# TensorE's order in attention slots: transposes ahead of the value burst, or behind it

## The diff under test

In each attention slot, TensorE's transposes move behind the value burst and the bit product. Nothing else is altered.

```diff
                 score_unit(pair, h, n, i, SLOTS * pair + s, not begun and s < 2)
-                if begun or s >= LAG_T:
-                    for j in two:
-                        transpose_half(pair, s, j, not begun and s == LAG_T)
                 if begun and i % BURST == BURST - 1:
                     attend(pair, s)
                 if i == 1 and not (last and n == 1):
                     sum_bits(h + 1, 1 - n, pair + n, begun >= 2 or (begun == 1 and n == 1))
+                if begun or s >= LAG_T:
+                    for j in two:
+                        transpose_half(pair, s, j, not begun and s == LAG_T)
```

## The program it belongs to

```python
q_bits = (einsum('bhsd,dk->bhsk', q, proj) > 0)      # q, k, v: 2 x 8 heads x 768 x 64; proj: 64 x 6
k_bits = (einsum('bhsd,dk->bhsk', k, proj) > 0)
mask = q_bucket[:, :, :, None] == k_bucket[:, :, None, :]
scores = where(mask, scale * matmul(q, k.transpose(0, 1, 3, 2)), -1e9)
scores = scores - max(scores, axis=-1, keepdims=True)
attn = exp(scores)
attn = attn / (sum(attn, axis=-1, keepdims=True) + 1e-09)
attn_out = matmul(attn, v)
...
h = maximum(maximum(x @ w1, x @ w2), x @ w3) @ w_out  # 1536 tokens, 512 -> 768 -> 512
...
out = g(h @ w_in) @ w_out                             # 512 -> 2048 -> 512
```

## Baseline

| | |
|---|---|
| median of 3 runs | 738.65 us (737.91 to 738.67) |
| the profiled execution | 737.58 us, span 735.8 us |
| busy: TensorE (PE), its weight loads (PEld) | 709.6 us (96%), 608.1 us (83%) |
| busy: VectorE (DVE), ScalarE (ACT), GpSimd (POOL) | 427.1 us (58%), 328.1 us (45%), 399.7 us (54%) |
| 69.6 to 216.0 us, all in attention (146.4 us): PE, DVE, ACT, POOL busy | 142.45, 122.99, 116.45, 115.61 us |
| granted TensorE clock in that stretch | 1.00 |

### Profiler output for the unedited kernel

How to read it: one execution, slowest core, us unless ns; L and a number is a source line. 1 busy time by engine, 2 the same in 40 slices (tenths; PEclk the granted TensorE clock), 3 DMA queues, 4 the chain that set the end, 5 groups by cost and what they waited for, 6 DMA issues and landing times.

```text
span 735.8 us, 12356 instructions
## 1 busy us (share of the span) xinstructions
PE 709.6 (96%) x3924; PEld 608.1 (83%) x3924; DVE 427.1 (58%) x663; ACT 328.1 (45%) x634; POOL 399.7 (54%) x471
## 2 busy tenths in 40 slices
PE   7799999999999999999999999989999999999997
PEld 4566666666666599999999999969999999999996
DVE  5787888888887344522355556563452235555554
ACT  4677778787877411111334343421111123333433
POOL 4767878878777723424645445372251464454531
PEclk9899999999999999999999999999999999999999
DMA  7325334433422211102211221231201222111202
GB/s 227 92 81 144 106 88 111 148 91 88 122 75 99 71 59 53 35 29 79 70 60 57 60 83 57 100 113 63 81 21 43 67 62 77 57 57 64 79 14 86
DMA packets 25114, 58.31 MB, mean 79 GB/s; under 512 B 3476, under 2 KB 5524, under 8 KB 25096
## 3 DMA queue, kind: packets, MB, share of 16 engines
q1 hardware_dynamic: 23368, 54.94, 24.6%
q10 hardware_dynamic: 1728, 3.15, 1.1%
HBM read 51.43 MB, written 3.15 MB: 74 GB/s over the span
## 4 chain that ended last, share of the span: by engine, by line
PE 61%; DVE 22%; issue 8%; ACT 7%; POOL 1%; DVEq 0%; ACTq 0%; POOLq 0%
PE bank L864 15%; PE bank L866 15%; PE bank L865 15%; DVE work_c L750 6%; PE bank L803 6%; PE bank L789 4%; DVE minus_max L671 4%; DVE pt L648 3%; DVE row_alone L657 3%; PE bank L820 3%; DVE work_a L747 3%; ACT work_a L588 3%; ACT g_high L473 2%; PE bank L823 2%; DVE k_mask L638 2%
## 5 line engine op out<-in xcount | busy, mean ns | idle before, releaser
L343 POOL TENSOR_TENSOR gate_cell<-identity 1x1 f32<-1x1 f32 x151 | 28.9, 192 | 272.7 <-PE bank L866 251.2
L750 DVE TENSOR_TENSOR work_c<-work_a,work_b 128x384 f32<-128x384 f32 x64 | 83.8, 1309 | 73.8 <-ACT work_a L588 73.8
L671 DVE TENSOR_REDUCE minus_max<-bank 128x1 f32<-128x768 f32 x96 | 91.3, 953 | 37.1 <-PE bank L823 36.6
L504 ACT ACTIVATE weights<-bank,minus_max 128x768 f32<-128x768 f32 x96 | 86.6, 902 | 37.1 <-DVE minus_max L671 34.2
L436 POOL TENSOR_TENSOR ring_low<-ring_raw,ring_high 128x512 fp32r<-128x512 f32 (+2 forms) x52 | 99.3, 1909 | 4.3
L864 PE MATMUL bank<-x_high,ring_high 128*128 x288 | 96.3, 334 | 0.0
L865 PE MATMUL bank<-x_low,ring_high 128*128 x288 | 96.2, 334 | 0.0
L866 PE MATMUL bank<-x_high,ring_low 128*128 x288 | 96.2, 334 | 0.0
L386 POOL TENSOR_SCALAR weights<-weights,row_inv,row_uniform 128x768 f32<-128x768 f32 x96 | 93.3, 978 | 0.0
L789 PE MATMUL bank<-identity,weights 128*128 128x128 f32 x576 | 85.2, 280 | 7.7 <-DVE pt L648 5.5
L864 PE MATMUL bank<-y_high,ring_high 128*128 128x384 f32 x256 | 86.9, 339 | 1.6 <-ACT work_b L586 1.6
(11 more groups left out here) (91 smaller groups left out, 1352.7 us busy)
## 6 DMA issues: line engine op xcount, KB each, us to landing
ring_raw<-w_up SPq DMA_DIRECT2D x12, 768.0 KB, 4.3
ring_raw<-w_in SPq DMA_DIRECT2D x32, 256.0 KB, 2.7
out_raw<-w_out SPq DMA_DIRECT2D x32, 256.0 KB, 2.6
q_raw<-q_t SPq DMA_DIRECT2D x16, 384.0 KB, 4.8
k_raw<-k_t SPq DMA_DIRECT2D x16, 384.0 KB, 5.6
both_raw<-q_t SPq DMA_DIRECT2D x16, 192.0 KB, 3.3
both_raw<-k_t SPq DMA_DIRECT2D x16, 192.0 KB, 3.4
v_raw<-v_r SPq DMA_DIRECT2D x16, 192.0 KB, 2.4
```

What stands on the lines that cost most here:

```text
L504: nc.scalar.activation(weights[:, i, :].rearrange("p (j k) -> p j k", j=2), bank[:, 2 * (i % 2):2 * (i % 2) + 2, 0:HALF], ACT.Exp, bias=mi ...
L671: nc.vector.tensor_reduce(minus_max[:, s:s + 1], bank[:, 2 * (i % 2):2 * (i % 2) + 2, 0:HALF], AX.XY, ALU.max, negate=True).then_inc(max_r ...
L750: nc.vector.tensor_tensor(work_c[:, j, :], work_a[:, j, :], work_b[:, j, :], ALU.add).then_inc(g_ready, 1)
```

## A guess before measuring

The prediction took attention to run close to TensorE's limit, idle about 0.6 us a head. An 8 us gain from the covered copy wait and the loss to evictions cancel; 1 us added for smaller waits: 739.5 us, range 733 to 746.

## Measured

New time over old: 1.0026, so close to no change.

The changed kernel took 739.98 us as the median of 20 runs, beside 738.38 us for the kernel before on the same chip: a ratio of 1.0026, 95% interval 1.0016 to 1.0035. It is slower by about 1.6 us. The profiled execution after has a span of 738.2 us, before 735.8 us.

The account below looks back on a forecast made before the run.

Parts of the forecast that it names:

- gain and loss: Attention: 8 us won by covering TensorE's copy wait, cancelled by about 0.6 us a head waiting for evictions.
- The copy wait goes: Tile 5's transposes: the 1.44 us burst covers the 0.54 us wait for VectorE's copy; some 0.6 us a head, 8 us.
- a head without a wait: TensorE in attention: three slot pairs of 4.41 us and 0.75 us for the bit product make 13.98 us, against 14.57.
- The bit product waits for the evictions: Tile 1: ScalarE's chain of some 4.1 us against 3.6 us of TensorE work; about 0.6 us a head lost.
- One microsecond for smaller waits: Attention's odd slots: 1 us added, since the exponential now ends shortly before the score that needs its bank.
- The way to slower: Tile 3's VectorE statistics collide with GpSimd's work, tile 4's maximum comes late: 0.7 us more a head, 749 us.

## Review

### Why the prediction was right, and where its terms were not

The main cause of the outcome is that the change makes two moves which nearly cancel in attention. The traces, up to the first matmul of the dense layers: 254.8 us before; 252.5 us with only the burst ahead of the transposes; 255.6 us with the bit product ahead as well. That is 2.4 us won and 3.2 us lost, 0.8 us net. The forecast was 739.5 us with about no change, and the kernel took 739.98 us: gain and loss were forecast to cancel, and they nearly do. Both were put at 8 us, 2.5 to 3.3 times what they measured. That the forecast was only 0.5 us off is in part luck: the two errors, 5.6 and 4.8 us, took each other away, and of the 1.6 us between the medians only 0.8 us is attention.

**The copy wait goes: right, its worth was wrong.** The forecast saw TensorE wait up to 0.54 us a head for VectorE's copy, expected the burst to cover it, and counted 0.6 us in each of 14 heads, 8 us. The wait did fall, from 5.5 to 0.9 us in all. But with the burst alone ahead a pair of heads went from 29.20 to 29.07 us only, and that kernel took 738.29 us, a ratio to before of 1.0012 (0.9991 to 1.0033). The step that failed is that TensorE's idle time can be turned into gain as a whole. One head cycle of the pair fell from 14.56 to 14.18 us; the other rose from 14.64 to 14.91 us, since TensorE now came to a limit that the wait had hidden: an operation of VectorE's statistics, three columns wide, stood for 2.84 us, until GpSimd's two subtractions (x_low 1.82 us, next queries 1.81 us) were over; the maximum and the copy behind it came late. Here x_low is what rounding leaves of attention's output. With x_low made by a copy of 0.82 us instead, which leaves out the subtraction, the same order of TensorE ran both cycles in 14.20 us, the pair in 28.40 us, and the kernel took 733.44 us, ratio 0.9927 (0.9901 to 0.9952); the order of before took 737.56 us with that copy. This shows the limit: there the burst is worth 0.74 us a pair, beside 0.13 us. The start of attention shows it with the subtraction left in: GpSimd makes x_low only from the third pair on, and with the burst alone ahead 2.1 of the 2.4 us were won before this held up a cycle. A smaller error lies in the idle time itself: the forecast took 13.98 us for a head without a wait, and the order that waited for nothing took 14.20 us, so of 0.6 us a head only 0.37 us (14.57 less 14.20) could be had.

The operation lasts until GpSimd is done: after the change it ended at 143.96 us, GpSimd's subtraction at 143.93; with the burst alone ahead and the copy, at 139.26 and 139.23; with no GpSimd operation running it took 0.16 us. In the program it waits only for VectorE's own maxima, and for nothing of GpSimd's. The Trainium skill, page "SBUF — State Buffer", section "SBUF: two separate sides", says that a VectorE operation in a two-port mode and a GpSimd operation need the same port pair, and that the one that starts first locks it for its whole length while the other stands. The traces agree with that in the times just given. No trace shows the operation's mode or the lock itself, so this reason is not shown here; the runs show only that the one lasts until the other ends.

**The bit product waits for the evictions: the wait was right, its price not.** The forecast put ScalarE's chain of operations up to these evictions at 4.1 us against 3.6 us of TensorE's work, and 0.6 us of wait a head. The trace after has the chain at 3.99 us, and a wait of 0.56 to 0.70 us in every head of the steady part. But 0.6 us of wait in each of 14 heads was again counted as 8 us; it cost 3.2 us. Against the kernel with the burst alone ahead, the cycle that had run free rose from 14.18 to 14.65 us, and the one that VectorE held already stayed at 14.88 us (14.91): there the new wait stands in place of the one for VectorE's copy, which fell from 2.4 to 0.9 us in all. With x_low by the short copy the bit product's place cost 0.78 us a pair instead of 0.46.

**One microsecond for smaller waits.** The forecast added it for scores that wait for their bank, without working it out. What there is, is one place: the score of slot 3 stands some 0.35 us once a pair, because the exponential that frees its bank needs a maximum that came behind the held statistics. The way to slower that the forecast named, 749 us if VectorE's statistics in slot 3 collide with GpSimd's work, did not show: in slot 3 that operation took 0.17 and 0.50 us. The collision was in slot 0, where it took 2.04 us before and 2.84 us after.

**The rest of the span.** Of the 2.4 us between the two profiled spans 1.6 us lie in the dense layers, where TensorE's stretch at 1.2 GHz between the batches fell behind two waits for VectorE (18 matmuls in 4 us at a mean granted clock of 0.73) instead of between them. From the first dense matmul to the end it is 480.9 to 481.0 us in the traces of before and of the three kernels with x_low by a copy, and 482.3 to 482.6 us in those of after, of the burst alone ahead and of the kernel with ScalarE's rounding of queries moved. No forecast was made for it. Whether the change moves the odds of that stretch, or whether this is chance, stays open: each kernel has one trace. The 0.8 us of attention are shown by the traces; the median's other 0.8 us (1.6 less 0.8) are no larger than this effect, and their cause is not shown.

An attempt to take the bit product's wait away, by moving the rounding of queries behind the evictions, took 744.6 us: it delayed GpSimd's share of the next head, and says nothing of the price of the wait.

### What to carry to other kernels

A wait on the busiest engine is worth what the next limit leaves of it, so before adding up waits over a loop, look at the second engine's own timeline for an operation that lasts longer than its shape explains; here three columns at 2.84 us gave the limit away. When a reordering moves two things past a third, price and try them one by one: the burst's move alone won time in attention, the bit product's lost it. And two waits in one cycle need not add: here, in one of a pair's two cycles, the new one cost nothing beside the old one.

### What the runs showed of the hardware

VectorE's operation on 128x3 elements took 0.16 us with no GpSimd operation running and up to 2.86 us beside GpSimd's subtractions. Over all seven traces, each one longer than 0.2 us (181 of them) ended 0.02 to 0.04 us behind the end of such a subtraction. It did not get in between two that followed each other: with the burst alone ahead it began at 139.42 us, the first subtraction ended at 140.45, the second at 142.23, and it ended at 142.26. 1.00 us less of GpSimd's work made it 1.00 us shorter.

TensorE's granted clock fell to its lower level, 1.2 GHz, for some microseconds between the batches, behind an idle gap of 2.01 us in the trace of before and of 2.57 us in that of after; whether that stretch lay ahead of another wait or behind the last one made 1.6 us in a span, twice what the change made in attention. Gaps alike do not always bring the fall: with x_low by a copy, the kernel before and the one with the burst alone ahead had gaps of 2.01 to 2.04 us and of 2.54 to 2.56 us at this place, and the granted clock stayed at 1.00.
